# Reordered loads, inverse row sums by column, and a first pair prepared by head in an attention and expert kernel

### What is the reference?

```python
scores = scale * np.matmul(q, k.transpose(0, 1, 3, 2))
thresh = np.max(scores, axis=-1, keepdims=True) - tau
scores = np.where(scores >= thresh, scores, -1000000000.0)
attn = np.exp(scores - np.max(scores, axis=-1, keepdims=True))
attn = attn / (np.sum(attn, axis=-1, keepdims=True) + 1e-09)
x = np.matmul(attn, v)                    # then laid out as (2304, 512)
h = x @ w_in
x = (h - np.tanh(h)) @ w_out
e_idx = np.argmax(x @ w_gate, axis=1)     # one expert for each token
...
    y = np.maximum(x[mask] @ w1[e], 0.0) @ w2[e]
    out[mask] = gate_w[mask, None] * eom[mask, e, None] * y
```

### What was edited?

- SyncE: in each round the loads of raw queries and keys for the next pairs move from the front to behind the first pair's values and store, ahead of the second pair's values. At the start of the dense layer, output weight chunks 2 to 4 are issued ahead of the token block 1.
- Row sums: epsilon stands beside each row sum in a second column; one reduction adds them, the reciprocal is taken over 18 columns of 128 rows, and after TensorE's turning only a copy is left.
- First pair: query scaling and low parts are made head by head, key head 1 by GpSimd, and TensorE starts with head 0 alone. GpSimd's hi loads of the second pair wait for those of the first.

```diff
@@ -127,7 +127,7 @@
         qst = [[sb1(f"qst{b}{s}", [P, 2 * SEQ + TAIL], f32r) for s in range(2)] for b in range(2)]
         negmax = sb1("negmax", [P, 2, 2])
         thr = sb1("thr", [P, 2])
-        rowsum = sb1("rowsum", [P, TILES * ITERS])
+        rowsum = sb1("rowsum", [P, TILES * ITERS, 2])
         sum_eps, rinv = sb1("sum_eps", [P, P]), sb1("rinv", [P, P])
         first.close()
 
@@ -211,7 +211,7 @@
         scores_ready, max_ready, thr_ready, exp_ready, prob_ready = sem("scores_ready"), sem("max_ready"), sem("thr_ready"), sem("exp_ready"), sem("prob_ready")
         q_scaled, qlow_ready, scale_step, first_split = sem("q_scaled"), sem("qlow_ready"), sem("scale_step"), sem("first_split")
         transposed, copied, pv_ready, out_copied, x_stored = sem("transposed"), sem("copied"), sem("pv_ready"), sem("out_copied"), sems("x_stored", 2)
-        eps_ready, rinv_ready, rinv_stored = sem("eps_ready"), sem("rinv_ready"), sem("rinv_stored")
+        sums_seen, eps_added, eps_ready, rinv_ready, rinv_stored = sem("sums_seen"), sem("eps_added"), sem("eps_ready"), sem("rinv_ready"), sem("rinv_stored")
         phase1_done = sem("phase1_done")
         x_loaded, x_scaled, xhi_ready, x_split = sems("x_loaded", 2), sem("x_scaled"), sem("xhi_ready"), sem("x_split")
         h_ready, tanh_ready, g_ready, ghi_ready, glo_ready, y_ready = sem("h_ready"), sem("tanh_ready"), sem("g_ready"), sem("ghi_ready"), sem("glo_ready"), sem("y_ready")
@@ -331,14 +331,15 @@
                 load_qk(s, 2 + s)
 
             def stores(it, more, second_next):
-                for s in range(2):
-                    if more:
+                if more:
+                    for s in range(2):
                         sp.wait_ge(winlo_ready, 2 * it + s + 1)
                         load_win(s, 2 * it + 2 + s)
-                    if second_next:
-                        sp.wait_ge(qklo_ready[s], 2 * it + 4)
-                        load_qk(s, 2 * it + 4 + s)
                 for s in range(2):
+                    if s == 1 and second_next:
+                        for r in range(2):
+                            sp.wait_ge(qklo_ready[r], 2 * it + 4)
+                            load_qk(r, 2 * it + 4 + r)
                     if s == 1 and not more:
                         sp.wait_ge(scores_ready, TILES * ITERS)
                         for f in range(2):
@@ -372,10 +373,11 @@
             sp.wait_ge(rinv_stored, 64 * ITERS)
             sp.sem_inc(phase1_done, 1)
 
-            load_x(sp, 1)
             for f in range(2, FC):
                 sp.wait_ge(woutlo_ready, f - 1)
                 sp.dma_start(wout_raw[f % 2], w_out[:, f * D:f * D + D]).then_inc(woutraw_loaded[f % 2], 16)
+                if f == 4:
+                    load_x(sp, 1)
 
             def load_raw(e, part):
 
@@ -463,7 +465,7 @@
                 last.then_inc(winlo_ready, 1)
 
             load_qk_hi(0, 0, 0)
-            PHASE1_CONST = 3 + 1 + 4 + 4 + 1
+            PHASE1_CONST = 3 + 1 + 4 + 4 + 2
 
             pool.memset(pad_rows[:, :], 0.0).then_inc(step_const, 1)
             pool.memset(ident[:, :], 0.0).then_inc(step_const, 1)
@@ -474,17 +476,21 @@
             pool.affine_select(out=ident[:, :], in_=ident[:, :], compare_op=ALU.not_equal, fill=1.0,
                                base=0, pattern=[[-1, P]], channel_multiplier=1).then_inc(step_const, 1)
             pool.memset(sum_eps[:, :], 1.0).then_inc(step_const, 1)
+            pool.memset(rowsum[:, :, :], EPS).then_inc(step_const, 1)
             for b in range(2):
                 for s in range(2):
                     pool.memset(qst[b][s][:, SEQ:SEQ + TAIL].bitcast(f32), 0.0).then_inc(step_const, 1)
             for h in range(2):
-                pool.wait_ge(step_const, 9 + 2 * h)
+                pool.wait_ge(step_const, 10 + 2 * h)
                 for s in range(2):
                     pool.memset(vt[s][h * HD:h * HD + HD, :, 1 - h, :], 0.0).then_inc(step_const, 1)
             pool.wait_ge(step_const, PHASE1_CONST)
             pool.sem_inc(const_ready, 1)
 
+            pool.wait_ge(qkhi_loaded[0], QK_PARTS)
             load_qk_hi(0, 1, 0)
+            pool.wait_ge(raw_loaded[0], 32)
+            pool.tensor_tensor(klo[0][0][:, 1, :], raw[0][:, SEQ + KW:], khi[0][0][:, 1, :], ALU.subtract).then_inc(qklo_ready[0], 1)
             split_qk(0, 1, 0)
             load_w_hi(0)
             load_qk_hi(1, 0, 1)
@@ -655,7 +661,9 @@
 
                 s, head, t = tiles(g)[a]
                 n = TILES * it + 2 * g + a
-                if (g, a) in ((0, 0), (NK, 1)):
+                if isinstance(it, int) and it == 0 and (g, a) == (0, 0):
+                    pe.wait_ge(first_split, 2)
+                elif (g, a) in ((0, 0), (NK, 1)) or isinstance(it, int) and it == 0 and (g, a) == (0, 1):
                     pe.wait_ge(qklo_ready[s], 2 * it + 2)
                     pe.wait_ge(qkhi_loaded[s], QK_PARTS * it + QK_PARTS)
                 wait(pe, prob_ready, n - 1)
@@ -972,7 +980,9 @@
                     copy_out(*before(it, g, 2))
 
             act.wait_ge(qkhi_loaded[0], QK_PARTS)
-            act.activation(by_head(qst[0][0]), by_head(qst[0][0]), ACT.Copy, scale=SCALE).then_inc(q_scaled, 1)
+            for a in range(2):
+                first_q = by_head(qst[0][0])[:, a, :]
+                act.activation(first_q, first_q, ACT.Copy, scale=SCALE).then_inc(q_scaled, 1)
             for g in range(GROUPS):
                 group(0, g, 0, True)
             with act.Fori(0, ITERS // 2 - 1) as j:
@@ -1118,17 +1128,20 @@
                     dve.wait_ge(thr_ready, GROUPS * it + g + 1)
                 tile = two(prob[r][:, a * SEQ:a * SEQ + SEQ])
                 dve.scalar_tensor_tensor(tile, score[a], thr[:, a:a + 1], tile,
-                                         ALU.is_ge, ALU.mult, accum_out=rowsum[:, columns(n, 1)]).then_inc(prob_ready, 1)
+                                         ALU.is_ge, ALU.mult, accum_out=rowsum[:, columns(n, 1), 0]).then_inc(prob_ready, 1)
 
             def add_eps(it):
 
                 dve.wait_ge(prob_ready, TILES * it + TILES)
-                dve.tensor_scalar(sum_eps[:, 0:TILES], rowsum[:, columns(TILES * it, TILES)], EPS, None, ALU.add).then_inc(eps_ready, 1)
+                dve.sem_inc(sums_seen, 1)
+                dve.tensor_reduce(sum_eps[:, 0:TILES], rowsum[:, columns(TILES * it, TILES), :], AX.X, ALU.add).then_inc(eps_added, 1)
+                dve.wait_ge(eps_added, it + 1)
+                dve.reciprocal(sum_eps[:, 0:TILES], sum_eps[:, 0:TILES]).then_inc(eps_ready, 1)
 
             def inverses(it):
 
                 wait(dve, rinv_stored, 64 * it)
-                dve.reciprocal(rinv[0:TILES, :], turned_sums[0:TILES, :]).then_inc(rinv_ready, 1)
+                dve.tensor_copy(rinv[0:TILES, :], turned_sums[0:TILES, :]).then_inc(rinv_ready, 1)
 
             def group(it, g, b, start=False):
 
@@ -1146,14 +1159,13 @@
 
             dve.wait_ge(raw_loaded[0], 32)
             dve.wait_ge(qkhi_loaded[0], QK_PARTS)
-            dve.tensor_tensor(klo[0][0][:, :, :], raw[0][:, SEQ:].rearrange("p (a n) -> p a n", n=KW),
-                              khi[0][0][:, :, :], ALU.subtract).then_inc(first_split, 1)
-            dve.wait_ge(q_scaled, 1)
+            dve.tensor_tensor(klo[0][0][:, 0, :], raw[0][:, SEQ:SEQ + KW], khi[0][0][:, 0, :], ALU.subtract).then_inc(first_split, 1)
             for a in range(2):
+                dve.wait_ge(q_scaled, a + 1)
                 dve.scalar_tensor_tensor(q_low(0, 0, a), raw[0][low_rows(a), 0:SEQ], SCALE, q_low(0, 0, a),
                                          ALU.mult, ALU.subtract).then_inc(first_split, 1)
             dve.wait_ge(first_split, 3)
-            dve.sem_inc(qklo_ready[0], 2)
+            dve.sem_inc(qklo_ready[0], 1)
             dve.wait_ge(const_ready, 2)
             dve.wait_ge(tau_loaded, 32)
             for g in range(GROUPS):
```

### What does the profiler show before the change?

One profiled execution on the slowest core, in us unless ns is written; L12 is line 12 of the kernel. 1 busy time (PEld: TensorE's weight loads), 2 busy tenths in 40 slices (PEclk: granted clock), 3 DMA queues, 4 the chain that ended last, 5 costly groups with the idle time before them and its releaser, 6 DMA issues.

```text
span 1071.3 us, 20876 instructions
## 1 busy us (share of the span) xinstructions
PE 995.7 (93%) x6545; PEld 870.1 (81%) x6546; DVE 523.6 (49%) x1129; ACT 337.3 (31%) x650; POOL 453.9 (42%) x376
## 2 busy tenths in 40 slices
PE   3969999999997999999999999998399999999994
PEld 3858888888886989899899898997388888888883
DVE  4858888888864634435335345343222223233221
ACT  3737766666640111111211211112022222222220
POOL 4877788657041101202112012003765665746640
PEclk9989999999998999999999999999699999999998
DMA  7667555673334240020020300005798887887610
GB/s 245 211 220 251 191 184 201 205 236 96 84 129 121 65 142 1 31 59 1 30 59 0 88 0 29 1 1 206 230 405 295 261 262 262 259 261 236 232 42 19
DMA packets 62701, 156.73 MB, mean 146 GB/s; under 512 B 11071, under 2 KB 23487, under 8 KB 58433
## 3 DMA queue, kind: packets, MB, share of 16 engines
q1 hardware_dynamic: 42640, 79.30, 23.7%
q0 software_dynamic: 16992, 71.33, 18.6%
q10 hardware_dynamic: 3024, 5.53, 1.7%
HBM read 139.78 MB, written 17.66 MB: 147 GB/s over the span
## 4 chain that ended last, share of the span: by engine, by line
PE 60%; DMA 13%; issue 9%; POOL 4%; DVE 3%; POOLq 3%; ACT 1%; SPq 1%; DVEq 0%; ACTq 0%
PE psum L755 18%; PE psum L763 17%; DMA w_sb<-w_experts 9%; PE psum L667 8%; PE psum L699 6%; PE psum L681 5%; POOL w_sb L588 3%; PE psum L909 3%; PE psum L889 2%; POOLq L617 1%; PE psum L824 1%; DMA rows<-w_out 1%; DMA out<-y_out,y_tok 1%; DVE prob L1120 1%; DVE negmax L1103 1%
## 5 line engine op out<-in xcount | busy, mean ns | idle before, releaser
L588 POOL TENSOR_TENSOR w_sb<-w_raw,w_sb 128x1024 f32 (+1 forms) x64 | 151.0, 2386 | 88.4 <-DMA w_sb<-w_experts 87.6
L1189 DVE TENSOR_TENSOR g<-psum,tanh 128x384 f32<-128x384 f32 x96 | 53.4, 557 | 217.2 <-ACT tanh L996 217.2
L996 ACT ACTIVATE tanh<-psum 128x384 f32<-128x384 f32 x96 | 47.2, 492 | 288.6 <-PE psum L755 288.6
L755 PE MATMUL psum<-x_hi,win_hi 128*128 128x384 f32 x384 | 132.4, 345 | 0.0
L940 ACT ACTIVATE prob<-psum,negmax 128x576 f32<-128x576 f32 x144 | 101.2, 739 | 93.6 <-DVE negmax L1103 92.1
L755 PE MATMUL psum<-x_hi,win_lo 128*128 128x384 f32 x384 | 129.2, 336 | 0.0
L755 PE MATMUL psum<-x_lo,win_hi 128*128 128x384 f32 x384 | 128.9, 336 | 0.0
L667 PE MATMUL psum<-klo,qst 128*128 128x288 f32 x320 | 102.4, 339 | 24.8 <-DVEq L1156 14.8
L1103 DVE TENSOR_REDUCE negmax<-psum 128x1 f32<-128x576 f32 x144 | 104.4, 749 | 34.3 <-PE psum L667 33.0
L889 PE MATMUL psum<-w_sb,xt_hi 128*128 x368 | 118.9, 404 | 1.6 <-DVE xt_lo L1336 1.6
L763 PE MATMUL psum<-wout_hi,g_hi 128*128 128x512 f32 x288 | 113.6, 394 | 7.0 <-DVE wout_lo L1183 6.5
(11 more groups left out here) (150 smaller groups left out, 1739.5 us busy)
## 6 DMA issues: line engine op xcount, KB each, us to landing
w_raw<-w_experts SPq DMA_DIRECT2D x64, 512.0 KB, 4.6
w_sb<-w_experts POOLq DMA_DIRECT2D x32, 1024.0 KB, 9.1
raw<-qk SPq DMA_DIRECT2D x16, 640.0 KB, 4.8
khi<-qk POOLq DMA_DIRECT2D x16, 640.0 KB, 6.0
qst<-qk POOLq DMA_DIRECT2D x16, 576.0 KB, 8.3
xr<-routed ACTq DMA_DIRECT2D x21, 257.0 KB, 4.5
raw<-q_packed SPq DMA_DIRECT2D x16, 288.0 KB, 5.8
x_t<-xpair SPq DMA_DIRECT2D x16, 288.0 KB, 2.4
```

The source lines that it names most:

```text
L588: pool.tensor_tensor(w_sb[:, columns(o + EW, CH)], raw_part[:, n * CH:n * CH + CH], w_sb[:, columns(o, CH)], ALU.subtract).then_inc(wlo_re ...
L755: last = pe.matmul(hps[f % 2], w[:, o:o + P], x[:, c, :], start=c == 0 and n == 0, stop=c == DC - 1 and n == 2)
```

### How fast was the old version?

| | before |
|---|---|
| median of 3 runs | 1072.3 us (1069.41 to 1073.46) |
| profiled execution: time, span | 1072.9 us, 1071.3 us |
| PE (TensorE matmul) busy | 995.7 us, 93% |
| DVE (VectorE) busy | 523.6 us, 49% |
| ACT (ScalarE) busy | 337.3 us, 31% |
| POOL (GpSimd) busy | 453.9 us, 42% |
| PE busy in 0 to 10, 10 to 20 us | 0.00, 3.21 us |
| PE busy in 60 to 100 us, granted clock | 30.87 us, 0.87 |
| PE busy in 100 to 200 us, granted clock | 97.06 us, 1.00 |
| PE busy in 300 to 390 us, granted clock | 83.08 us, 0.96 |

### What was expected?

The prediction took TensorE, busy for 93% of the span, as the bound and counted its waits: 9.1 + 2.4 + 5.7 + 1.5 + 0.5 = 19 us, so 1053 us; it predicted 1054 us, range 1049 to 1062.

### Faster or slower?

Faster: a run takes 2.3% less time than it did.

| | before | after |
|---|---|---|
| median of 4 runs | 1071.3 us (1069.41 to 1073.46) | 1047.26 us (1046.07 to 1047.83) |
| profiled execution: time, span | 1072.9 us, 1071.3 us | 1047.83 us, 1046.2 us |
| PE busy | 995.7 us, 93% | 992.2 us, 95% |

The ratio of after to before is 0.9774, 95% interval 0.9751 to 0.9796: 24 us faster.

What follows compares the result with a forecast made beforehand.

Steps and rivals of the forecast that it cites:

- Values: Round 1: issuing second-round values first removes all 9.1 us of waiting and about 2.4 us of slow products behind it.
- Output weights: Dense layer start: issuing chunk f=2 first removes 5.7 of 6.5 us waiting and some 1.5 us of slow matmuls.
- First pair: Kernel start: half of the low part comes earlier, counted as 0.5 us of the 14.8 us wait.
- Row sums: Row sums in the rounds: the shorter reciprocal lies beside TensorE's work and gains nothing.
- The way to slower: Later raw queries and keys exhaust GpSimd's slack; TensorE waits 4 us in six rounds, about 1077 us; chance slower 0.03.

### Why was the prediction right in its direction and too high in its time?

The time fell by 24 us, from 1071.3 to 1047.3 us; forecast were 19 us, to 1054 with 1049 to 1062. Most of the gain comes from two loads on which TensorE had waited: the values put ahead of the raw queries and keys took 11.7 us off the kernel before when that alone was changed (1070.6 to 1058.9 us), and the raw output weights put ahead of the token loads took off 7.1 us alone (1063.5 us). The rest, and what the forecast missed, comes from shorter work of VectorE on the row sums: with the old row sums put back into the changed kernel it took 1052.0 us, 4.8 us more than 1047.3. Of the 6.7 us between 1054 and 1047.3 the row sums are these 4.8; 1.0 us is the lower median of the kernel before (1071.3, where the forecast started from 1072.3), and 0.9 us was added to the forecast's own sum, as 1072.3 less 19.2 is 1053.1 and not 1054.

**Values: right.** The forecast took 9.1 us for the wait and 2.4 us for the slow matmuls behind it, 11.5 us; alone they gave 11.7 (95% interval 10.3 to 14.0). With nothing else changed the granted clock from 60 to 100 us rose from 0.87 to 1.00 and TensorE's busy time there from 30.87 to 36.76 us; in the whole change the latter is 39.42. By the starts of VectorE's masks about 1 us of the 11.7 was not in the argument: the reordering also moved GpSimd's work away from VectorE's later additions of epsilon (3.0 us won) and into the one of round 2 (1.9 us lost). That 1 us is no more than what such starts differ by between two executions of the same attention code (up to 1.6 us).

**Output weights: right.** Forecast 5.7 and 1.5 us, 7.2 in all; alone they gave 7.1 (interval 4.6 to 9.3). The load of the weight chunk f=2, on which TensorE had waited, took 8.2 us and not the 6.5 of the estimate, but it was issued at 313.3 us and not 314.5, so it landed at 321.5, close to the 321 estimated, and TensorE did not wait for it. TensorE never waited for the token loads that were put back, up to 395 us.

**First pair: mis-sized, to nothing.** The forecast counted 0.5 us. TensorE did begin 2.2 us earlier (12.6 us for 14.8) and the first mask came 1.1 us earlier. Alone, this part measured 1071.95 us, 1.0011 of the kernel before (0.9999 to 1.0022): the wait for the values ended when their load landed (69.9 us, 69.2 before), and absorbed it. In the changed kernel that wait is gone, but TensorE waits 1.4 us in round 1 for GpSimd, which starts on the second pair 1.3 us later (its first subtraction for it at 20.99 us, 19.69 before). What this part is worth in the changed kernel no run isolates.

**Row sums: the step that failed.** The forecast said that the shorter reciprocal lies beside TensorE's work and gives nothing, and it did not mention the addition of epsilon. It gave no row for either. Changed alone, the row sums took 4.0 us off (ratio 0.9959, 0.9945 to 0.9973), and within the whole change they are worth 4.8 us. The work lay on TensorE's path. VectorE was busy for 49% of the span, but for 85.7 of the 100 us from 100 to 200, and the groups that also hold the row sums' work were longer than the others: in round 5 the masks of groups 0 and 1 stood 4.7 us apart, where 3.6 is usual. TensorE waited 9.9 us in 11 pieces for VectorE's masks in the kernel before, a wait that the forecast did not count; with only the row sums changed it was 3.2 us in 7. Two things were in it:

- The reciprocal: 0.95 us on 18 rows of 128, for 0.28 us of a copy and 0.27 us of a reciprocal on 128 rows of 18. At group 2 the copy comes just ahead of the row maximum that TensorE's next scores depend on, and the masks gained 0.6 to 0.7 us there in each round. With the old row sums put back into the changed kernel, these places alone account for 4.8 us by the masks.
- The addition of epsilon: 0.17 us by itself, up to 1.53 us in the kernel before. It could not end before the GpSimd operation beside it. In the changed kernel with nothing but this operation put back as it was, one such addition took 2.84 us beside a GpSimd scaling of 3.13, and the time rose to 1050.3 us. What this part costs depends on where GpSimd happens to be: with the whole of the old row sums put back the longest addition took 1.15 us.

The Trainium skill, "SBUF — State Buffer", section "Who interferes with whom", says that a `tensor_scalar` can enter a mode that uses the pair of ports which VectorE shares with GpSimd, that whoever issues first then has it for its whole instruction while the other blocks, and that a `tensor_reduce` never contends on trn2. The traces agree on both: 0.17 us alone and up to 2.84 us beside GpSimd for the one, 0.18 to 0.19 us in every round for the other. By that page the swap of the one for the other was a change of its own, which the forecast did not price.

**The way to slower: did not come.** It had raw queries and keys arriving too late for GpSimd. From 76 to 300 us TensorE, in the changed kernel, waits for nothing but 1.1 us for masks and 0.5 us for a copy of ScalarE. GpSimd's waits for TensorE's scores before its hi loads (30.3 us) are gone, and its waits for loaded high weights rose from 22.0 to 47.6 us: it stands still as long, only elsewhere.

What stays open: the four parts alone sum to 21.5 us, the whole brought 23.3 to 24. The intervals of the four leave 1.2 to 2.4 us of play to each, so this gap is not clear of noise. The masks point the other way: by the last of them the parts alone had gained 6.0, 12.2, 1.6 and 0.5 us, 20.3 together, and the whole 17.5. Part of that is an overlap, as the values put first and the new row sums both shorten the additions of epsilon of rounds 3 to 6; the rest was not followed.

### What carries over to other kernels?

An engine that is busy for half of the span can still be the last to arrive in one place of a loop: take the short waits that return in each round, add them up and follow each to the operation ahead of it, before a saving there is put at nothing. Where a tiny VectorE operation varies tenfold between rounds, look at what GpSimd does at that moment, and try a kind of operation that does not wait for it, as the reduction did not here. And a gain ahead of a wait that ends when a load lands is worth nothing until that wait is gone.

### What did the runs show of the hardware?

- VectorE's addition of a scalar to 128x18 fp32 values in SBUF took 0.17 to 0.18 us by itself, and 0.24 to 2.84 us when it began while a GpSimd arithmetic operation had at least 0.2 us left to run; it ended within 0.1 us of that operation. GpSimd's issues of loads did not hold it (0.17 us at 124.69 us with only the values moved). A reduction of the same row sums (0.18 to 0.19 us) and a reciprocal of 128x18 (0.27 us) were not held up, at 201.93 and 202.15 us inside a GpSimd subtraction that ended at 203.37 us.
- Something like it shows for an operation with two inputs in SBUF: the low part of an output weight chunk took 0.68 us as a rule, but 1.50 us at 320.99 us in the changed kernel, beside two GpSimd operations on the tokens. This timeline has them:

```profile
320.65 1.29 POOL L544 TENSOR_TENSOR x_lo<-x_sb,x_hi 128x384 fp32r<-128x384 f32 x1 [1.58 <-ACT x_hi L1040]
...
320.99 1.50 DVE L1195 TENSOR_TENSOR wout_lo<-rows,wout_hi 128x512 fp32r<-128x512 f32 x1
...
321.91 1.46 POOL L539 TENSOR_TENSOR x_sb<-x_lo,x_hi 128x384 f32<-128x384 f32 x1
```

- It seems to work in both directions there: GpSimd's product at 321.91 us took 1.46 us, where the one at 318.06 us took 1.01. No run here isolates this.
